# Attention, experts and a last layer: a head's products with v in one burst of five key blocks

## The edit

All five key blocks of a head's product with v are issued in one burst after the scores and turns of k == 3, instead of two at k == 3, two at k == 4 and one at k == 0 of the next step. The output is copied by ScalarE at the beginning of k == 4 and turned by TensorE at the end of k == 4; the turned output is copied by ScalarE at the beginning of k == 0. Both copies stand ahead of the copy of the turned chunk in ScalarE's queue; before they stood behind the exponential of k == 0 and k == 1.

```diff
-            def values(n, keys):
+            def values(n):
                 if not live(n):
                     return
-                if 0 in keys:
-                    pe.wait_ge(s_te, CH * (n + 1))
-                    pe.wait_ge(s_re, n + 1)
-                    pe.wait_ge(s_vin[n % 2], (n // 2 + 1) * 32)
-                    pe.wait_ge(s_v0, 1)
-                for kc in keys:
+                pe.wait_ge(s_te, CH * (n + 1))
+                pe.wait_ge(s_re, n + 1)
+                pe.wait_ge(s_vin[n % 2], (n // 2 + 1) * 32)
+                pe.wait_ge(s_v0, 1)
+                for kc in range(CH):
...
-                if FULL in keys:
-                    ins.then_inc(s_pv, 1)
+                ins.then_inc(s_pv, 1)
...
                     scores(g)
                     turn(g - LAG, batch_at(i, 2) if k == 2 else None)
-                    if k == 0:
-                        values(i - 2, (4,))
-                    if k == 1:
-                        out_T(i - 2)
                     if k == 2:
                         turn_rest(i - 1)
                     if k == 3:
-                        values(i - 1, (0, 1))
+                        values(i - 1)
                     if k == 4:
-                        values(i - 1, (2, 3))
+                        out_T(i - 1)
...
                 for k in range(CH):
                     g = CH * i + k
+                    if k == 4:
+                        out_copy(i - 1)
+                    if k == 0:
+                        o_copy(i - 2)
                     turned(g - LAG)
                     if k == 2:
                         turned_rest(i - 1)
                     exp_(g)
-                    if k == 0:
-                        out_copy(i - 2)
-                    if k == 1:
-                        o_copy(i - 2)
```

## The computation

```python
# attention: batch 4, heads 8, seq 576, head_dim 64; float32
scores = scale * np.matmul(q, k.transpose(0, 1, 3, 2))
thresh = np.max(scores, axis=-1, keepdims=True) - tau
scores = np.where(scores >= thresh, scores, -1000000000.0)
attn = np.exp(scores - np.max(scores, axis=-1, keepdims=True))
attn = attn / (np.sum(attn, axis=-1, keepdims=True) + 1e-09)
out = np.matmul(attn, v)
# then: rows to 8 experts (512 -> 1024 -> 512), the best one of each row by cosine,
# and a last layer (512 -> 2048, softplus, 2048 -> 512)
```

## Where the time went without the edit

| what | value |
|---|---|
| median of 3 runs | 1147.25 us (1146.99 to 1147.85) |
| the profiled execution, its span | 1146.91 us, 1145.2 us |
| TensorE, VectorE, ScalarE, GpSimd busy, share of the span | 94%, 52%, 49%, 46% |
| 305 to 345 us (attention): TensorE, VectorE, ScalarE busy of 40 us | 39.73, 32.45, 33.08 us |
| granted TensorE clock, 65 to 105 us, 105 to 145 us, 145 to 345 us | 0.91, 0.96, 1.00 |
| one head, from its first product with v (203.53 us) to that of the next (213.43 us) | 9.90 us |
| products with v, TensorE busy in all | 109.1 us |
| TensorE's waits for the load of v, 40 to 330 us | 9.8 us in 4 waits |

### Its profile

How to read it: one execution, slowest core, us unless ns; L and a number is a source line. 1 busy time by engine, 2 the same in 40 slices (tenths; PEclk the granted TensorE clock), 3 DMA queues, 4 the chain that set the end, 5 groups by cost and what they waited for, 6 DMA issues and landing times. The chain is left out here.

```text
span 1145.2 us, 18078 instructions
## 1 busy us (share of the span) xinstructions
PE 1079.3 (94%) x5747; PEld 849.1 (74%) x5748; DVE 600.3 (52%) x1222; ACT 555.5 (49%) x997; POOL 521.8 (46%) x496
## 2 busy tenths in 40 slices
PE   4988999989997599999999997899999999999997
PEld 3766777767775488888888886688788788788886
DVE  5866887878883212122121212755655555565564
ACT  4765788778782322222122223645445445454454
POOL 7555687776652164467445753123132223222221
PEclk9998999999998799999999999899999999999999
DMA  3475233253212756866786674000100010010010
GB/s 109 143 220 184 73 116 83 74 167 94 73 58 78 270 208 187 312 233 239 268 326 237 246 251 158 17 19 19 38 10 29 1 46 18 9 37 19 1 38 19
DMA packets 59936, 135.32 MB, mean 118 GB/s; under 512 B 24280, under 2 KB 28120, under 8 KB 57056
## 3 DMA queue, kind: packets, MB, share of 16 engines
q0 software_dynamic: 14496, 84.94, 21.3%
q1 hardware_dynamic: 45376, 49.58, 14.3%
HBM read 76.83 MB, written 19.92 MB: 84 GB/s over the span
## 5 line engine op out<-in xcount | busy, mean ns | idle before, releaser
L1368 POOL TENSOR_TENSOR gl<-rc,gh 128x512 fp32r<-128x512 f32 (+1 forms) x80 | 92.9, 1181 | 300.5 <-ACT gh L1496 300.5
L988 POOL TENSOR_TENSOR ring<-raw,ring 128x1024 f32 (+1 forms) x64 | 151.1, 2390 | 47.6 <-DMA ring<-raw 47.5
L564 DVE TENSOR_REDUCE nmx<-sc_ps 128x1 f32<-128x576 f32 x160 | 120.5, 753 | 61.3 <-PE sc_ps L327 60.3
L451 ACT ACTIVATE ering<-sc_ps,nmx 128x576 f32<-128x576 f32 x160 | 117.8, 736 | 11.9 <-DVE nmx L564 11.8
L1399 PE MATMUL c_h<-c_xT,ring 128*128 128x512 f32 (+2 forms) x320 | 120.6, 377 | 3.1 <-DVE c_xT L1520 3.1
L1546 DVE TENSOR_SCALAR rc<-c_h 128x512 f32<-128x512 f32 (+1 forms) x80 | 51.0, 637 | 137.1 <-ACT ea L1483 135.3
L326 PE MATMUL sc_ps<-khl,qhh 128*128 128x288 f32 x320 | 107.7, 351 | 14.1 <-POOL khl L775 12.2
L1400 PE MATMUL c_h<-c_xT,ring 128*128 128x512 f32 (+2 forms) x320 | 120.8, 377 | 0.0
L462 ACT ACTIVATE pT<-t_ps 128x512 f32<-128x512 f32 (+1 forms) x160 | 90.1, 563 | 62.0 <-PE t_ps L344 59.3
L376 PE MATMUL o_ps<-pT,v 128*64 128x320 f32 (+1 forms) x640 | 109.1, 455 | 11.3 <-DMA v<-in_v_dram 9.8
L1401 PE MATMUL c_h<-c_xT,ring 128*128 128x512 f32 (+2 forms) x320 | 119.5, 373 | 0.0
(11 more groups left out here) (201 smaller groups left out, 2311.6 us busy)
## 6 DMA issues: line engine op xcount, KB each, us to landing
ring<-raw POOLq DMA_DIRECT2D x16, 2048.0 KB, 10.2
raw<-in_moe_w_dram POOLq DMA_DIRECT2D x14, 2048.0 KB, 9.6
q_in<-in_q_dram SPq DMA_DIRECT2D x64, 144.0 KB, 2.8
k_in<-in_k_dram SPq DMA_DIRECT2D x64, 144.0 KB, 2.8
xs<-rows_in SPq DMA_DIRECT2D x25, 256.0 KB, 4.1
slots_out<-ys SPq DMA_DIRECT2D x25, 256.0 KB, 4.4
v<-in_v_dram SPq DMA_DIRECT2D x32, 128.0 KB, 2.6
first<-in_moe_w_dram SPq DMA_DIRECT2D x2, 2048.0 KB, 11.0
```

The costliest lines, as they stand in the source:

```text
L451: nc.scalar.activation(flat(ering[g % 2]), halves(sc_ps[g % NS]), ACT.Exp, bias=nmx[:, g % 4, 0:1]).then_inc(s_e, 1)
L564: nc.vector.reduce_max(nmx[:, at, 0:1], halves(sc_ps[g % NS]), AX_XY, negate=True).then_inc(s_max, 1)
L988: ins = nc.gpsimd.tensor_tensor(ring[:, bass.ds(side, 1), 2 * u + 1, w].rearrange("p o w -> p (o w)"), raw[u][:, w], ring[:, bass.ds(side, ...
```

## Forecast, written ahead of the run

TensorE's queue order bounds attention at 9.9 us a head; after the change the loop through VectorE and the score buffers sets 10.05 us. Terms +2.6 - 1.6 - 0.5 = +0.5 us gave 1147.7 us, range 1141.5 to 1152.5.

## Timing with the edit

Slower: a run takes 0.92% more time than it did.

The change makes the kernel slower: 1159.53 us in the median of 5 runs (1155.90 to 1161.65) against 1147.51 us (1146.99 to 1149.39) before, a ratio of 1.0092 with a 95% interval of 1.0074 to 1.0111. The profiled execution took 1156.58 us, span 1154.8 us, against 1146.91 us and 1145.2 us before, so the traces show a loss of 9.6 us of span, some 2 us less than the 12.0 us between the medians. The runs after the change spread over 5.8 us, those before over 2.4 us.

The account below looks back on a forecast made before the run.

Parts of the forecast that it names:

- TensorE by itself would save 0.7 us a head: Attention: two bursts fewer and no wait for output copies remove about 0.7 us a head, 9.2 us by TensorE alone.
- The loop through VectorE and the score buffers takes all of it back: After the burst, the fifth scores need a buffer the third mask frees; the loop closes at 10.05 us a head, against 9.9.
- The three rounds: VectorE's maximum and mask rounds after the burst, 1.40 us each, 1.88 us with thresholds and reciprocal; 0.84 + three rounds, about 5.05.
- the +2.6 us of the sum: Attention: the loop's +0.13 us a head on some 20 heads at full clock, +2.6 us.
- About -1.6 us on the eight heads at the granted clock of 0.91 to 0.96: Attention heads at reduced clock: about -1.6 us on eight heads, where TensorE's share stretches less.
- -0.5 us in the drain: The drain, the last head's work: the change was to save 0.5 us there.

## Review

### Why the prediction was wrong

The prediction was 1147.7 us with a range of 1141.5 to 1152.5, and no change within 0.2% as the likeliest. Measured were 1159.5 us, 0.92% slower (interval 0.74% to 1.11%).

The main cause of the outcome: the burst of five key blocks holds TensorE for 2.85 us without new scores, so that the others must do a head's work in what is left, and then VectorE or ScalarE, not TensorE, sets when the head is done. An ordinary head takes 9.91 to 10.07 us instead of 9.91, and one in which a batch is ranked 11.45 us instead of 10.8. Together with the last step, in which the whole burst stands ahead of the last scores, this makes 5.8 us of the 10.1 us that the traces show at the last product. The rest came with TensorE's clock and the waits for v. With a third buffer for v in both kernels the granted clock was 1.00 from 60 to 340 us, and at the last burst the changed kernel was 6.2 us behind, all but 0.2 us of it from these three.

That the burst and not the early copies does it is shown by the kernel with the burst alone, the copies and the turn of the output put back: 1.7% slower than before the change, with heads of 10.39 to 10.62 us, though that kernel also has 10.8 us of waits for the output's copy that the changed one doesn't have. That VectorE counts is shown by leaving out its threshold work: heads without a sum of squares went from 9.91 to 10.03 us down to 9.65 us in the changed kernel and stayed at 9.91 us in the one before, and the cost of the change fell from 12.0 to 4.6 us. That ScalarE counts is shown by moving, on top of that, its sums of squares of a finished batch into the burst: ten of the eleven heads that had stayed at about 10.05 us went to 9.65 us. No run moved the squares with the threshold in place. With all waits for v taken away by a third buffer for it, the change still cost 9.6 of its 12.0 us.

Step by step:

- "TensorE by itself would save 0.7 us a head" was not reached in any run; the shortest heads, without the threshold, took 9.64 us, so 0.3 us of it is shown. The terms hold where they can be seen: the burst took 2.85 us (204.80 to 207.65) where 2.84 us were forecast; turns to scores took 0.45 us (209.96 to 210.41) where turns to products take 0.53 us. The Trainium skill, TensorEngine Tiling (Array Packing), Key Properties, says that changing the tiling mode drains TensorE. The products with v use tiles of 128 by 64 and the scores and full turns beside them 128 by 128, and the trace is in line with it: about 0.1 us into the burst and 0.15 us beyond its columns. No run took the change of tiles by itself.
- "The loop through VectorE and the score buffers takes all of it back" was right where VectorE sets the head with two rounds that carry a threshold: 6.05 us from the first scores after the burst to the fifth was forecast, 6.01 us was measured, and 10.05 us a head against 10.03. The three rounds were put at 5.05 us; from the lengths that were given, 1.40 us and 1.88 us with extra work, they come to 4.68 us with one long round and 5.16 us with two. Measured were 5.12 us (208.48 to 213.60). And it holds for five of the twenty ordinary steps: four others, which also waited for masks, took 9.91 us, and the remaining eleven, which carry a sum of squares and wait for ScalarE's copy, took 10.03 to 10.27 us, most of them 10.05 us, nearly the same time by chance. So +2.35 us for the ordinary heads agrees with the +2.6 us of the sum in part by luck.
- The three heads with a ranked batch were not in the sum at all. They lose 0.63, 0.67 and 0.67 us, 2.0 us together. With the threshold left out and the squares moved these steps took 10.56 to 10.59 us, against 10.46 to 10.47 us before the change without the threshold, so nearly all of that loss goes with the same two loops.
- "About -1.6 us on the eight heads at the granted clock of 0.91 to 0.96" failed, and with the wrong sign. That clock was a mean. Taken in slices, the kernel ran at 1.00 but for a few microseconds at about 0.50, which follow TensorE's waits for v. No gain showed in the rest, and what matters is what runs in the slow stretch: the steps with the two bursts at half clock (5.60 and 4.60 us instead of 2.92) took 2.1 us more than the same heads before. The other steps around waits for v lose 0.6 us more.
- "-0.5 us in the drain" (the last head's work, when no new head follows) failed: it was +1.5 us to the last burst and +1.6 us in it. Before, the last scores were issued with two of five key blocks of the next-to-last head made. With the change the whole burst stands ahead of them, and behind them lies a chain of waits that fewer products don't shorten: last scores to last burst took 7.13 us before and 7.02 us after. TensorE then idles more on the way, and in this trace its clock falls for the last burst. That part is not in every run: with the threshold left out, the same kernel had the same waits in its drain, and its last burst took 2.91 us.

Here is the drain after the change, in stretches of 2 us: width, busy time of TensorE, its weight loads, VectorE, ScalarE and GpSimd (with instructions), then the granted clock, the share and the rate of the DMA queues.

```profile
 356.00:358.00 2.00, 1.23 (x10) 0.85 (x8) 1.86 (x5) 2.00 (x5) 0.00 (x0) 1.00 0.00 0
 358.00:360.00 2.00, 0.66 (x4) 0.42 (x5) 0.42 (x4) 1.20 (x3) 1.30 (x4) 1.00 0.00 0
 360.00:362.00 2.00, 1.27 (x11) 1.02 (x13) 0.00 (x0) 1.03 (x2) 0.00 (x0) 0.89 0.00 0
 362.00:364.00 2.00, 2.00 (x10) 0.94 (x8) 0.00 (x0) 0.00 (x0) 0.00 (x0) 0.50 0.03 8
 364.00:366.00 2.00, 2.00 (x14) 0.88 (x10) 0.00 (x0) 0.00 (x0) 0.00 (x0) 0.76 0.00 0
```

And the same place before the change:

```profile
 350.00:352.00 2.00, 1.83 (x17) 1.53 (x17) 0.07 (x1) 1.57 (x4) 0.07 (x1) 1.00 0.03 8
 352.00:354.00 2.00, 1.27 (x10) 0.77 (x10) 0.00 (x0) 0.74 (x2) 1.00 (x3) 1.00 0.00 0
 354.00:356.00 2.00, 2.00 (x16) 1.04 (x12) 0.00 (x0) 0.00 (x0) 0.00 (x0) 1.00 0.00 0
```

The last burst began at 361.69 us after the change and at 353.20 us before. In the 6 us ahead of it TensorE was busy for 3.16 us after the change and for 5.10 us before; the burst ran at 0.50 at first in the one and at 1.00 in the other. In the changed kernel without the threshold it was busy for 3.15 us in the 6 us ahead, and the burst ran at 1.00:

```profile
354.13 0.66 PE L344 MATMUL t_ps<-ident,prob 128*128 128x128 f32 x4 [1.41 <-ACT pT L456]
...
357.16 2.91 PE L375 MATMUL o_ps<-pT,v 128*64 128x320 f32 x20 [0.73 <-ACT pT L456]
```

Summed up, the forecast had +2.6 - 1.6 - 0.5 = +0.5 us. The trace has +2.35 for the ordinary heads, +2.0 for the ranked ones, +2.7 for the heads around waits for v, and +3.1 for the drain, 10.1 us at the end of the last product and 9.6 us in the span. Between the medians the loss is 2.4 us more than between the profiled executions; where those are was not traced. The changed kernel's runs spread over 5.8 us, and over 3.1 us with a third buffer for v, but the kernel before spreads over 2.4 us and with the third buffer over 4.8 us, so the waits for v are not shown to make the spread.

### What to carry to other kernels

Joining pieces of an engine's work saves that engine's changeovers, 0.25 us each here by an estimate from the traces (0.15 us and 0.1 us above), but the gap that it makes for the others must fit what they have in store. Here a burst of 2.85 us met three score buffers and engines that were 80% busy (32.45 and 33.08 of 40 us), and they set the time from then on. When such a change takes an engine off the critical path, look at all the others for a second loop of nearly the same length, head by head and not for an average one, and count the end of a pipeline by itself, where a burst ahead of the last input is paid in full.

### What the runs showed of the hardware

A granted clock that reads as 0.91 over 40 us was full clock with short stretches at half. Before the change, the stretch from 83 to 89 us had 0.50 and 0.51 and that from 110 to 113 us 0.53. The 3 us ahead of them, in which TensorE was busy for 0.00 and 0.69 us, had 0.85 and 0.90, where the clock fell on the way, and the others around them 1.00. The Trainium skill, TensorE: Matmul & The Clock Gate, What's actually happening, names just two levels, 1.2 and 2.4 GHz; these records and the burst's two durations, 2.92 and 5.60 us, agree.

The clock also fell without one long idle stretch: in the drain after the change TensorE's waits were 1.41, 0.69 and 0.73 us with products between them. The same three waits in the changed kernel without the threshold left it at 1.00, and in the changed kernel with a third buffer for v nearly the same drain (3.16 of 6 us busy) ended in a whole burst at 0.50. So the cost of such a drain, 0 to 2.7 us here, can't be told from its waits. Near-equal waits for v differ in the same way. Around head 20 the stretches of 2 us, before the change and then after it, were:

```profile
 242.00:244.00 2.00, 0.37 (x6) 0.16 (x4) 1.72 (x5) 2.00 (x5) 1.43 (x2) 1.00 1.07 340
 244.00:246.00 2.00, 2.00 (x14) 1.32 (x15) 0.00 (x0) 0.42 (x1) 0.00 (x0) 1.00 0.92 324
```

```profile
 246.00:248.00 2.00, 0.46 (x5) 0.22 (x2) 1.99 (x4) 1.70 (x4) 1.92 (x2) 1.00 1.05 361
 248.00:250.00 2.00, 1.61 (x8) 1.01 (x10) 0.24 (x2) 0.94 (x2) 0.26 (x1) 0.73 0.96 324
 250.00:252.00 2.00, 2.00 (x10) 1.21 (x8) 0.00 (x0) 0.00 (x0) 0.00 (x0) 0.50 0.95 381
```

Waits for v of 1.6 and 1.9 us, with TensorE busy for 0.37 and 0.46 of 2 us, left the clock at 1.00 in the one and brought it to 0.50 in the other.
